# The last two token columns left out of the sorted order, and their up products placed ahead of two down stages

### What does this kernel compute?

```python
def _moe2_ref(x, w_in, w_out, g_ln):          # x: 4608 x 512, w_in: 512 x 1024, w_out: 1024 x 512
    h = x @ w_in
    h_max = np.max(h, axis=-1, keepdims=True)
    e = np.exp(h - h_max)
    sm = e / (np.sum(e, axis=-1, keepdims=True) + 1e-09)
    solu = h * sm
    mu = np.mean(solu, axis=-1, keepdims=True)
    var = np.mean((solu - mu) ** 2, axis=-1, keepdims=True)
    ln = (solu - mu) / np.sqrt(var + 1e-06) * g_ln
    return (ln @ w_out).astype(np.float32)
```

### Which lines change?

The last two columns of tokens get no rank. The ranks of the others are lowered by the number of these late tokens with experts before theirs, for which VectorE has four more small operations. Blocks 0 to 33 are as before, now of the 34 sorted columns; blocks 34 and 35 are the two late columns, whose records are copied from `rec` instead of read back, and whose results go to `out` by a plain strided transfer that ScalarE issues. The loop ends one block earlier. Behind it the order on TensorE is `up(34)`, rows of 35, hidden 33, `up(35)` into banks 6 and 7, `down(33)`, `down(34)`, `down(35)`; the last goes to bank 0, and the other engines' orders are changed to suit.

```diff
     SLOT, TOKEN, GATE = 0, 1, 2
+    LATE = 2
+    SORTED = BLK - LATE
     AHEAD = 3
     SAFE_TILES = (AHEAD * P - 1) // W + E
     assert SAFE_TILES <= MIN_TILES
...
         x_rows = [small(f"x_rows{h}", [P, DM]) for h in range(2)]
+        last_res = x_rows[0]
         xT_hi = small("xT_hi", [P, KD, W], F32R)
...
         h_all = bank12[:, :, :].rearrange("p a f -> p (a f)")
+        h_last = bank67.rearrange("p a f -> p (a f)")
+
+        def out_rows(t):
+            return out.rearrange("(m p j) d -> m j p d", p=P, j=J)[t // J, t % J]
...
@@ -711,9 +721,10 @@
             eng.wait_ge(rec_ok, 4)
             eng.wait_ge(rank_ok, 1)
             first = 1 + len(cuts)
+            eng.tensor_copy(by_rank[:, SORTED:BLK, :], rec[:, SORTED:BLK, :]).then_inc(late_ok, 1)
             for part in range(3):
                 gather_tile(first + part)
-                store_ranks(range(part * BLK // 3, (part + 1) * BLK // 3))
+                store_ranks(range(part * SORTED // 3, (part + 1) * SORTED // 3))
             with eng.Fori(first + 3, MIN_TILES) as t:
                 gather_tile(t)
             eng.wait_ge(tiles_ok, 2)
...
             eng.wait_ge(ranks_in, 16)
+            eng.wait_ge(late_ok, 1)
...
                 scatter_block(t)
-            for t in range(BLK - AHEAD, BLK):
+            for t in range(BLK - AHEAD, SORTED):
                 scatter_block(t)
-            eng.wait_ge(stored, 16 * BLK)
+            eng.wait_ge(stored, 16 * SORTED)
...
-            def up(t):
+            def up(t, h=bank12):
 
                 eng.wait_ge(t_hi, t + 1)
-                h = bank12
-                if later(t):
+                if later(t) and h is bank12:
                     eng.wait_ge(hid_ok, t)
...
-            def down(t):
-                if later(t):
+            def down(t, late=False):
+                if later(t) and not late:
                     eng.wait_ge(res_ok, t)
                 for c in range(KF):
                     if c % (KF // 2) == 0:
                         eng.wait_ge(hT_hi[c // (KF // 2)], t + 1)
-                    eng.matmul(y_bank[0], hidT_hi[:, c, :], wout_hi[:, c, :], start=(c == 0), stop=False)
-                    eng.matmul(y_bank[0], hidT_hi[:, c, :], wout_lo[c // (KF // 2)][:, c % (KF // 2), :], start=False, stop=False)
+                    eng.matmul(bank0[:, :] if late else y_bank[0], hidT_hi[:, c, :], wout_hi[:, c, :], start=(c == 0), stop=False)
+                    eng.matmul(bank0[:, :] if late else y_bank[0], hidT_hi[:, c, :], wout_lo[c // (KF // 2)][:, c % (KF // 2), :], start=False, stop=False)
                 for c in range(KF):
                     if c % (KF // 2) == 0:
                         eng.wait_ge(hT_lo[c // (KF // 2)], t + 1)
-                    last = eng.matmul(y_bank[0], hidT_lo[:, c, :], wout_hi[:, c, :], start=False, stop=(c == KF - 1))
+                    last = eng.matmul(bank0[:, :] if late else y_bank[0], hidT_lo[:, c, :], wout_hi[:, c, :], start=False, stop=(c == KF - 1))
                 last.then_inc(down_done, 1)
...
             down(0)
-            with eng.Fori(1, BLK - 2) as t:
+            with eng.Fori(1, BLK - 3) as t:
                 solu_block(t)
-            up(BLK - 1)
-            for t in range(BLK - 2, BLK):
-                hid_transposed(t)
-                down(t)
+            up(BLK - 2)
+            rows_transposed(BLK - 1)
+            hid_transposed(BLK - 3)
+            up(BLK - 1, bank67)
+            down(BLK - 3)
+            hid_transposed(BLK - 2)
+            down(BLK - 2)
+            hid_transposed(BLK - 1)
+            down(BLK - 1, late=True)
...
-            eng.wait_ge(rank_stored, 16 * BLK)
-            eng.dma_start(by_rank[:, :, :], rank_rec.rearrange("(t p) w -> p t w", p=P)).then_inc(ranks_in, 16)
+            eng.wait_ge(rank_stored, 16 * SORTED)
+            eng.dma_start(by_rank[:, 0:SORTED, :], rank_rec.rearrange("(t p) w -> p t w", p=P)[:, 0:SORTED, :]).then_inc(ranks_in, 16)
...
-            def exp_hid(t):
+            def late_rows_out():
+                t = BLK - 2
+                eng.wait_ge(down_done, t + 1)
+                eng.wait_ge(stored, 16 * SORTED)
+                eng.activation(res[:, :], y_bank[0], ACT.Copy).then_inc(res_ok, 1)
+                eng.wait_ge(res_ok, t + 1)
+                eng.dma_start(out_rows(t), res[:, :]).then_inc(late_out, 16)
+
+            def last_rows_out():
+                eng.wait_ge(down_done, BLK)
+                eng.activation(last_res[:, :], bank0[:, :], ACT.Copy).then_inc(last_ok, 1)
+                eng.wait_ge(last_ok, 1)
+                eng.dma_start(out_rows(BLK - 1), last_res[:, :]).then_inc(late_out, 16)
+                eng.wait_ge(late_out, 32)
+
+            def exp_hid(t, h=h_all):
                 eng.wait_ge(hmax_ok, t + 1)
                 if later(t):
                     eng.wait_ge(ln_ok, t)
-                eng.activation(hid[:, :], h_all, ACT.Exp, scale=gate_of(t), bias=g_max[:, :],
+                eng.activation(hid[:, :], h, ACT.Exp, scale=gate_of(t), bias=g_max[:, :],
                                accum_out=e_sum[:, :]).then_inc(hexp_ok, 1)
...
             solu_block(0)
-            with eng.Fori(1, BLK - 2) as t:
+            with eng.Fori(1, BLK - 3) as t:
                 solu_block(t)
+            rows_hi(BLK - 1)
+            exp_hid(BLK - 2)
+            hid_hi(BLK - 3)
+            normalise(BLK - 2)
+            exp_hid(BLK - 1, h_last)
+            result_out(BLK - 3)
             hid_hi(BLK - 2)
-            exp_hid(BLK - 1)
-            result_out(BLK - 2)
             normalise(BLK - 1)
             hid_hi(BLK - 1)
-            result_out(BLK - 1)
+            late_rows_out()
+            last_rows_out()
...
             cut_up_lo(1, [0])
+            link(eng.tensor_tensor(cnt, cum_v[:, :, BLK - 1], cum_v[:, :, SORTED - 1], ALU.subtract))
+            link(eng.tensor_tensor_scan(t_before, ones_f[:, 0:E], cnt, 0.0, ALU.mult, ALU.add))
+            link(eng.tensor_tensor(t_before, t_before, cnt, ALU.subtract))
+            link(eng.tensor_tensor(delta, delta, t_before, ALU.add))
             link(eng.tensor_tensor(place_v, onehot_v, delta.unsqueeze(2).broadcast_to([P, E, BLK]), ALU.mult))
             link(eng.tensor_reduce(rank_f, place.rearrange("p (e c) -> p c e", c=BLK), X, ALU.add))
             eng.tensor_tensor(rank_u[:, :], pos_f, rank_f, ALU.subtract).then_inc(rank_ok, 1)
...
-            def row_max(t):
+            def row_max(t, h=h_all):
                 eng.wait_ge(up_done[1], t + 1)
                 if later(t):
                     eng.wait_ge(hexp_ok, t)
-                eng.tensor_reduce(n_max[:, :], h_all, X, ALU.max, negate=True).then_inc(umax_ok, 1)
+                eng.tensor_reduce(n_max[:, :], h, X, ALU.max, negate=True).then_inc(umax_ok, 1)
                 eng.wait_ge(umax_ok, t + 1)
                 eng.tensor_tensor(g_max[:, :], n_max[:, :], gate_of(t), ALU.mult).then_inc(hmax_ok, 1)
...
             eng.wait_ge(ranks_in, 16)
+            eng.wait_ge(late_ok, 1)
...
             solu_block(0)
-            with eng.Fori(1, BLK - 2) as t:
+            with eng.Fori(1, BLK - 3) as t:
                 solu_block(t)
-            row_max(BLK - 1)
+            row_max(BLK - 2)
+            rows_lo(BLK - 1)
+            solu(BLK - 2, None)
+            row_max(BLK - 1, h_last)
+            hid_lo(BLK - 3)
+            solu(BLK - 1, None, h_last)
             hid_lo(BLK - 2)
-            solu(BLK - 1, None)
             hid_lo(BLK - 1)
```

More of the change, by code:

```diff
@@ L378, in attention_moe_solu_kernel @@
         ranks_in = sem("ranks_in")
+        late_ok = sem("late_ok")
         w_in_in = sem("w_in_in")
@@ L417, in attention_moe_solu_kernel @@
         stored = sem("stored")
+        late_out = sem("late_out")
+        last_ok = sem("last_ok")
         umax_ok = sem("umax_ok")
@@ L1561, in _, with solu @@
             LN_STEPS = 9 + 3 * NEWTON
-            def solu(t, t_rows):
+            def solu(t, t_rows, h=h_all):
                 at = t * LN_STEPS
                 eng.wait_ge(hexp_ok, t + 1)
-                eng.scalar_tensor_tensor(out=hid[:, :], in0=h_all, scalar=gate_of(t), in1=hid[:, :],
+                eng.scalar_tensor_tensor(out=hid[:, :], in0=h, scalar=gate_of(t), in1=hid[:, :],
                                          op0=ALU.mult, op1=ALU.mult).then_inc(hid_ok, 1)
```

### What does the profiler show before the change?

The page is one execution under the profiler, slowest core; times in us unless marked ns, Lnnn a source line. Parts: engine busy times, 40 slices in busy tenths (PEclk is TensorE's granted clock), DMA queues, the critical chain, the costliest instruction groups (busy, mean ns, idle before and its releaser), DMA issues.

```text
span 1142.0 us, 20423 instructions
## 1 busy us (share of the span) xinstructions
PE 1060.4 (93%) x7378; PEld 923.6 (81%) x7378; DVE 544.1 (48%) x1381; ACT 381.2 (33%) x608; POOL 333.3 (29%) x347
## 2 busy tenths in 40 slices
PE   2699998289999999999999999999999999999994
PEld 1588887179999999999999988888888888888883
DVE  2466467841114111211421136676677677677662
ACT  2365564221224122211421123333333343343341
POOL 1799840436247630100111001112122121221210
PEclk9699899589999999999999999999999999999997
DMA  9899912383116111121111111111111111111100
GB/s 242 205 228 266 285 73 84 157 332 144 40 37 196 54 46 37 46 58 46 37 37 55 38 38 47 37 46 40 43 46 37 46 43 39 46 38 45 46 28 19
DMA packets 42551, 97.77 MB, mean 86 GB/s; under 512 B 11920, under 2 KB 11920, under 8 KB 42000
## 3 DMA queue, kind: packets, MB, share of 16 engines
q1 hardware_dynamic: 19648, 48.76, 15.0%
q0 software_dynamic: 9952, 28.92, 8.2%
q10 hardware_dynamic: 12912, 19.54, 4.7%
HBM read 64.63 MB, written 32.58 MB: 85 GB/s over the span
## 4 chain that ended last, share of the span: by engine, by line
PE 90%; DVE 3%; DMA 2%; POOL 1%; issue 1%; SPq 1%; ACT 1%; POOLq 0%; DVEq 0%; ACTq 0%
PE bank L905 6%; PE bank L906 6%; PE bank L907 6%; PE bank L992 6%; PE bank L922 6%; PE bank L921 6%; PE bank L926 6%; PE bank L973 6%; PE bank L968 6%; PE bank L969 6%; PE bank L993 6%; PE bank L997 6%; PE bank L802 4%; PE bank L776 3%; PE bank L787 3%; PE bank L983 3%
## 5 line engine op out<-in xcount | busy, mean ns | idle before, releaser
L1456 DVE SCALAR_TENSOR_TENSOR reluT_lo<-bank,reluT_hi 128x512 fp32r<-128x512 f32 x76 | 51.9, 690 | 312.3 <-ACT reluT_hi L1173 310.6
L905 PE MATMUL bank<-xT_hi,w_hi 128*128 128x256 f32 x608 | 172.9, 284 | 1.6 <-DVE xT_lo L1449 1.6
L906 PE MATMUL bank<-xT_lo,w_hi 128*128 128x256 f32 x608 | 172.9, 284 | 0.0
L907 PE MATMUL bank<-xT_hi,w_lo 128*128 128x256 f32 x608 | 172.8, 284 | 0.0
L921 PE MATMUL bank<-w_hi,reluT_hi 128*128 128x512 f32 x304 | 120.2, 395 | 0.0
L905 PEld LDWEIGHTS bank<-xT_hi,w_hi 128*128 128x128 f32 x608 | 117.5, 193 | 2.7 <-issue 2.0
L922 PE MATMUL bank<-w_lo,reluT_hi 128*128 128x512 f32 x304 | 118.5, 390 | 0.0
L906 PEld LDWEIGHTS bank<-xT_lo,w_hi 128*128 128x128 f32 x608 | 117.5, 193 | 0.7
L907 PEld LDWEIGHTS bank<-xT_hi,w_lo 128*128 128x128 f32 x608 | 117.5, 193 | 0.0
L992 PE MATMUL bank<-wout_hi,hidT_hi 128*128 128x512 f32 x288 | 116.2, 404 | 0.4 <-ACT hidT_hi L1255 0.4
L993 PE MATMUL bank<-wout_lo,hidT_hi 128*128 128x512 f32 x288 | 113.2, 393 | 0.0
(11 more groups left out here) (195 smaller groups left out, 2012.7 us busy)
## 6 DMA issues: line engine op xcount, KB each, us to landing
raw<-in_moe_w_dram SPq DMA_DIRECT2D x6, 2048.0 KB, 9.5
y_slot<-y_res ACTq DMA_DIRECT2D x38, 256.0 KB, 2.0
k_raw<-in_k_dram SPq DMA_DIRECT2D x12, 768.0 KB, 20.3
q_raw<-in_q_dram SPq DMA_DIRECT2D x64, 144.0 KB, 13.0
v_raw<-in_v_dram SPq DMA_DIRECT2D x8, 1152.0 KB
x_tok<-x_pair ACTq DMA_DIRECT2D x4, 2304.0 KB, 10.3
y_slot<-zero_row SPq DMA_DIRECT2D x1, 3584.0 KB, 34.3
win_raw<-in_moe_w_in_dram SPq DMA_DIRECT2D x1, 2048.0 KB, 15.2
```

What stands on the lines that cost most here:

```text
L905: eng.matmul(hT_bank[g][:, f % 2, :], w1_hi[:, c, chunk], xT_hi[:, c, :], start=(c == 0), stop=False)
L906: eng.matmul(hT_bank[g][:, f % 2, :], w1_hi[:, c, chunk], xT_lo[:, c, :], start=False, stop=False)
L907: last = eng.matmul(hT_bank[g][:, f % 2, :], w1_lo[:, c, chunk], xT_hi[:, c, :], start=False, stop=(c == KD - 1))
```

### How long did it take before?

| before | us |
|---|---|
| time, median of 3 (lowest to highest) | 1143.12 (1136.62 to 1144.2) |
| the profiled execution: its time, and its span | 1143.77, span 1142.0 |
| TensorE busy | 1060.4 (93%) |
| one block of the dense loop, 1084.05 to 1096.40 | 12.35, TensorE busy throughout |
| VectorE busy in that block | 8.43 |
| the last block on VectorE, from reading the up products (1113.19) to the end of `ln_bias` (1118.95) | 5.76 |
| TensorE in the last stretch, 1121 to 1142 | 8.83 busy of 21.00 |

### What was predicted before the run?

TensorE was taken to set the time where the change acts. From 1143.1 us, minus 6.0 (wait and slow clock), plus 1.0 (new waits), minus 1.5 (last store), gave 1136.6 us, 8 times in 10 between 1132.0 and 1141.5.

### Faster or slower?

Change in run time: -1.2%.

| | before | changed |
|---|---|---|
| time, median (lowest to highest), 4 runs each | 1142.26 us (1136.62 to 1144.2) | 1126.33 us (1124.29 to 1130.63) |
| changed over before, 95% interval | | 0.9879 (0.9848 to 0.9909) |
| the profiled execution: time, span | 1143.77, 1142.0 us | 1130.63, 1128.9 us |

In a second group of runs, with 6 of the changed kernel and 10 of the kernel before, the ratio was 0.9862 (0.9834 to 0.9891). The prediction was 1136.6 us, with 1132.0 as its lower bound. It had forecast 6.5 us; the change brought 13.8 us by the ratio, 15.9 between the medians and 13.1 between the two profiled spans. (The ratios here are not the quotients of the medians shown, so gains told by one and by the other differ.)

A forecast was written before the change was run, and what follows sets the result against it.

The forecast's parts named there:

- The step that failed: At the last store: indirect DMA lands 3.6 us after the copy, ScalarE's plain transfer in 2.0; 1.5 us less.
- The wait and the slow clock: TensorE before the last down stage: 3.0 us waiting, then 0.9 on transposes and 2.1 on matmuls at half clock; 6.0 goes.
- What comes back: Last third of both late down stages: TensorE waits 0.8 and 0.6 us for VectorE's low halves; plus about 1.0 net.
- The way to a slower kernel: Low-half waits turn out several us long and halve the clock through two down stages: about +10 us, 1147 us.
- The four more operations at the ranks and the fewer stores of records: VectorE's four operations fall into an idle stretch and cost nothing; two fewer record stores on GpSimd are off the path.
- the bound to which the prediction gave 1 chance in 10: Whole kernel: faster by over 1%, chance 0.10; within 1% had 0.86, slower by over 1% 0.04.

### Why was the prediction wrong?

**The step that failed.** The prediction priced the last store as the path to its landing: 3.6 us for the indirect DMA, 2.0 for the plain transfer, so 1.5 us less. (The two figures differ by 1.6; the sum has 1.5.) The comparison of the two kinds was right: in kernels closed without the drain the span ends 3.9 us behind the last copy with the indirect store and 2.5 with the plain one, 1.4 apart. But the sum ended at the landing. The kernel before had landed its store at 1134.0 and its span ended at 1142.0, and the 8.0 us between stand in no term of the prediction: the prediction put the gain there at nothing, without a reason, although the change takes GpSimd out of the last stores. In the traces the term of the store measured 9.0 us, 7.5 more than it was given. With the store changed alone and the order left, the kernel gained 9.0 us by the ratio (0.9921, interval 0.9892 to 0.995) and 6.6 by the medians, where this step gave 1.5.

**The wait and the slow clock: right in mechanism, the clock's price too high.** The prediction took 6.0 us for them: 3.0 of waiting and 3.0 of matmuls and transposes at half the clock. Filling that wait with unused matmuls brought the spacing of the last down stage from 0.43 to 0.23 us, so the clock followed the wait. It gave back 2.3 us in place of 3.0 against the profiled kernel before, and 1.6 against two other traces with the old order. Part of the 3.0 was no clock: nine matmuls at 0.20 us too much are 1.8 and not the 2.1 of the prediction, and that stretch also holds a wait of 0.4 us for ScalarE's copy of the first high half, which a faster clock doesn't shorten.

**What comes back: the mechanism was right, the size too large.** The prediction expected TensorE to wait 0.8 and 0.6 us for the low halves, which stand behind a whole normalisation on VectorE, and 1.0 us net. The weight loads waited 0.5 and 0.3 us for them. From the last gather of rows to the last matmul it took 42.1 us in the kernel before, 39.7 with the wait filled, and 37.0 with the new order: behind the clock's part, 2.7 of the 3.0 us of waiting were gained, so 0.3 came back and not 1.0. In all the order brought 5.1 us in the profiled pair (4.3 against the two other traces) where the prediction had 5.0. That this fits so well is in part luck: the clock's part and what comes back were both priced too high, in the profiled pair by the same 0.7 us, and they have opposite signs. The order alone measured a ratio of 0.9972 (0.9949 to 0.9996), 0.5 to 5.8 us.

**The way to a slower kernel: did not come.** The short waits, 0.6 us at the longest, never lost the clock, which stands at 1.00 from 1090 us to the last matmul.

**The four more operations at the ranks and the fewer stores of records: no cost or gain seen.** The four operations run from 225.8 to 226.6 us on VectorE in the changed kernel, and the chain that leads to the first transposes of the routed stage does not pass through them: it goes through GpSimd's index copies and the gather of rows. From the first transposes of the routed stage to the last gather of rows it took 857.6 us before and 858.2 in the changed kernel; over the traces of ten other runs it was 857.3 to 858.9, with and without these operations.

**The range.** It ended at 1132.0, and the time was 1126.33. Order and two kinds of store together, 6.5 us, are 0.6%; with the drain it is 1.2 to 1.4%, and so past the bound to which the prediction gave 1 chance in 10.

No variant that was run beat the changed kernel: without the drain as well it took 1129.35 us beside its own 1125.62, the intervals of the ratios overlap, and the traces have the same end. With the banks of the last two down products swapped besides, it took 1128.6 us. The new order and the flag, with all columns left in the sort, came to a ratio of 0.9905 with far less to change.

### What carries over to other kernels?

Before pricing a change at the end of a kernel, set the landing of the last transfer against the end of the span: here 8.0 us stood between them in which no engine showed an instruction, more than any term of the sum. Let GpSimd finish early, so that its drain lies beside other engines' work, or close without it where every transfer has been waited for. And move independent matmuls into the last dependent wait of TensorE; here they saved 4.3 to 5.1 us, of which 1.6 to 2.3 were the slow clock behind the wait.

### What did the runs show of the hardware?

- GpSimd's drain at the close took 7.6 us (9.8 against 2.1 us behind the last indirect instruction). From GpSimd's last wait to the end of the span it was 8.0, 7.9 and 7.9 us in three kernels, whether the last indirect transfer had just landed or ten us before, and it runs beside other engines' work.
- A store of 256 KB lands 2.7 to 2.8 us after the issue of the indirect DMA and 2.0 us after that of the plain one on ScalarE's queue. The Trainium skill puts the first byte at about 1 us for GpSimd's path and 0.6 for ScalarE's ("DMA: Bandwidth & Descriptors", Specifications); no run here shows the first byte, but the difference has the same sign.
- The same idle wait of 3.0 us of TensorE cost 1.6 us of slow clock in two traces and 2.3 in a third; in the changed kernel waits of up to 0.6 us cost none.
- The times of one kernel spread by some 10 us (1135.93 to 1146.51 for the kernel before in one group). In the traces the spread enters early: the first transposes of the routed stage start between 226.8 and 232.8 us, and from there to the last gather all kernels agree within 1.6 us. Differences of 5 us at the end were read from the traces with more certainty than from the medians.
